# Folding the two frequency blocks before the last inverse transform of a long convolution

### What is the reference?

```python
u = x * v
y = irfft(rfft(u, 2 * S) * rfft(h_filt, 2 * S))[:S]     # S = 12480, per channel
z = x * y                                              # the gate
r = np.maximum(z @ moe_w_in, 0.0)
z = (r * r) @ moe_w_out                                # first layer
h = z @ moe2_w_in
g = np.maximum(h, 0.0) + alpha * np.minimum(h, 0.0)
out = g @ moe2_w_out                                   # second layer
```

### What was edited?

For groups 3 to 15 the 98 rows are ordered as even rows, then odd rows, and the 98 frequencies as two bands of 49. The first and second data block of a group (of 98 partitions each, now holding the two bands) are added and subtracted elementwise first. The sum, times the first table's 49 columns, gives the even rows; the difference, times its other 49 columns, gives the odd rows. Each matmul now stands alone in PSUM (start and stop both true) and has 49 moving columns in place of 98; their number is the same. VectorE makes the sums of groups 3 to 7, GpSimd those of groups 8 to 15 and all differences. TensorE takes both halves of a group in one burst. The sums of groups 3 to 7 use two areas of the third raw weight buffer, later ones one new area, the differences overwrite the imaginary part. ScalarE waits once for the end of group 7 before it writes over the third raw weight buffer.

```diff
+FOLDED = 3
+HALF_R = R // 2
+ROW_ORDER = np.concatenate([np.arange(0, R, 2), np.arange(1, R, 2)])
+BANDS = np.concatenate([np.arange(HALF_R), R + np.arange(HALF_R)])
...
-    SUM_AT = {(1, 1): 16, (1, 2): 17, (1, 6): 18, (1, 15): 19, (2, 2): 20, (2, 7): 21,
-              **{(i, 7 + 4 * n): 16 + 2 * i + n for i in range(3, STATIC + 1) for n in range(2)}}
-    GATE_AT = {(1, 1): 16, (1, 2): 17, (1, 8): 18, (2, 2): 19, (2, 4): 20, (2, 8): 21,
-               **{(i, 8 + 4 * n): 16 + 2 * i + n for i in range(3, STATIC + 1) for n in range(2)}}
+    SUM_AT = {(1, 1): 8, (1, 6): 9, (2, 2): 10, **{(i, 7): 8 + i for i in range(3, STATIC + 1)}}
+    GATE_AT = {(1, 1): 16, (1, 2): 17, (1, 8): 18, (1, 10): 19, (2, 4): 20, (2, 6): 21,
+               **{(i, 8 + 2 * n): 16 + 2 * i + n for i in range(3, STATIC + 1) for n in range(2)}}
...
         def round_0():
             for m in range(ROUND_0):
-                sum_half(pe, m)
+                if m % 2 == 0:
+                    sum_group(pe, m // 2)
...
+                        if short_behind(i) and s == 3:
+                            act.wait_ge(last_done, ROUND_0)
...
     def gpsimd_program(pool):
-        pool.wait_ge(w_out2_loaded, 16)
-        pool.wait_ge(sign_ready, 1)
         for n, at in enumerate(parts):
+            if n == 0:
+                if 2 * FOLDED < ROUND_0:
+                    fold_difference(pool, FOLDED)
+                pool.wait_ge(w_out2_loaded, 16)
+                pool.wait_ge(sign_ready, 1)
             ...
+            if FOLDED + n + 1 < ROUND_0 // 2:
+                fold_difference(pool, FOLDED + n + 1)
         ...
+        for q in range(ROUND_0 // 2, GROUPS):
+            fold_sum(pool, nc.gpsimd, q)
+            fold_difference(pool, q)
...
                     if isinstance(i, int) and i == 0 and s == STEPS - 1:
                         for m in range(PAIRS + 4, ROUND_0):
+                            if m == ROUND_0 - 2:
+                                for q in range(FOLDED, ROUND_0 // 2)[4:]:
+                                    fold_sum(dve, nc.vector, q)
                             gate_half(dve, m)
+                    if isinstance(i, int) and i == 0 and s % 4 == 1:
+                        for q in range(FOLDED, ROUND_0 // 2)[s // 4:s // 4 + 1]:
+                            fold_sum(dve, nc.vector, q)
...
+    def fold_sum(engine, operations, q):
+        b = BUFFER[q]
+        engine.wait_ge(gt_loaded[b], 16 * loads_of(q))
+        if 2 * q < ROUND_0:
+            engine.wait_ge(w_lo_ready, 24)
+            if q - 2 >= FOLDED:
+                engine.wait_ge(last_done, 2 * (q - 1))
+        elif q - 1 >= FOLDED:
+            engine.wait_ge(last_done, 2 * q)
+        operations.tensor_tensor(folded_bands(q)[0], gt_buffers[b][:R, 0], gt_buffers[b][:R, 1], ALU.add
+                                 ).then_inc(sum_folded, 1)
+
+    def fold_difference(pool, q):
+        pool.wait_ge(sum_folded, q - FOLDED + 1)
+        nc.gpsimd.tensor_tensor(folded_bands(q)[1], gt_buffers[BUFFER[q]][:R, 0], gt_buffers[BUFFER[q]][:R, 1],
+                                ALU.subtract).then_inc(difference_folded, 1)
...
+            pe.wait_ge(sum_folded, q - FOLDED + 1)
+            pe.wait_ge(difference_folded, q - FOLDED + 1)
+        for h in (2 * q, 2 * q + 1):
+            ...
             pe.wait_ge(gated, h - 1)
             for n in range(GN):
                 for half in range(2):
-                    last = by_channel_halves(h, half, n, half == 0, half == 1)
-        last.then_inc(last_done, 1)
+                    if q < FOLDED:
+                        last = by_channel_halves(h, gt_buffers[b][:R, half], idft98_sb[:R, half, :R], n, 0,
+                                                 half == 0, half == 1)
+                    else:
+                        at = slice(HALF_R * half, HALF_R * (half + 1))
+                        last = by_channel_halves(h, folded_bands(q)[half], idft98_sb[:R, 0, at], n, HALF_R * half,
+                                                 True, True)
+            last.then_inc(last_done, 1)
```

More of the change, by code:

```diff
@@ L62, in feed_forward @@
     STATIC = 7
-    SUM_AT = {(1, 1): 16, (1, 2): 17, (1, 6): 18, (1, 15): 19, (2, 2): 20, (2, 7): 21,
-              **{(i, 7 + 4 * n): 16 + 2 * i + n for i in range(3, STATIC + 1) for n in range(2)}}
-    GATE_AT = {(1, 1): 16, (1, 2): 17, (1, 8): 18, (2, 2): 19, (2, 4): 20, (2, 8): 21,
-               **{(i, 8 + 4 * n): 16 + 2 * i + n for i in range(3, STATIC + 1) for n in range(2)}}
-    assert sorted(SUM_AT.values()) == sorted(GATE_AT.values()) == list(range(ROUND_0, HALVES))
+    SUM_AT = {(1, 1): 8, (1, 6): 9, (2, 2): 10, **{(i, 7): 8 + i for i in range(3, STATIC + 1)}}
+    GATE_AT = {(1, 1): 16, (1, 2): 17, (1, 8): 18, (1, 10): 19, (2, 4): 20, (2, 6): 21,
+               **{(i, 8 + 2 * n): 16 + 2 * i + n for i in range(3, STATIC + 1) for n in range(2)}}
+    assert sorted(SUM_AT.values()) == list(range(ROUND_0 // 2, GROUPS))
+    assert sorted(GATE_AT.values()) == list(range(ROUND_0, HALVES))
     DRAIN = PAIRS * (NT - 1) - 1
@@ L83, in feed_forward @@
     acc = [ps[:, 4 + k, :] for k in range(2)]
-    first_pass, sum_half, gate_half, load_group, load_first_half, last_done, gated, w_hi_ready, w_lo_ready, alpha_loaded = last_stage
+    first_pass, sum_group, fold_sum, fold_difference, gate_half, load_group, load_first_half, last_done, gated, w_hi_ready, w_lo_ready, alpha_loaded = last_stage
     PIECES = 24
@@ L175, in square_by_act, with late_part @@
         return s in (0, 8, 12) and not (s == 0 and short_behind(i))
-    def late_half(at, i, s):
+    def late_part(at, i, s):
         return [at[i, s]] if isinstance(i, int) and (i, s) in at else []
@@ L256, in one_round @@
                         second_product(1, (s - LAG - 3) // 2 % PAIRS, pair_width(l2)).then_inc(g2_used, 1)
-                for m in late_half(SUM_AT, i, s):
-                    sum_half(pe, m)
+                for q in late_part(SUM_AT, i, s):
+                    sum_group(pe, q)
         def round_0():
             for m in range(ROUND_0):
-                sum_half(pe, m)
+                if m % 2 == 0:
+                    sum_group(pe, m // 2)
                 second, first = m - 6, (m - 3) // 2 if m <= 5 else m - 4
@@ L452, in one_round @@
                         gate_half(dve, s // 2 + 4)
-                    for m in late_half(GATE_AT, i, s):
+                    for m in late_part(GATE_AT, i, s):
                         gate_half(dve, m)
@@ L621, in long_convolution @@
     last_done, gated = sem("last_done"), sem("gated")
+    sum_folded, difference_folded = sem("sum_folded"), sem("difference_folded")
+    folded_0 = mem["w_raw"][2][:R].rearrange("p (b n w) -> p b n w", b=2, n=GN)
+    folded_1 = mem["folded"][:R]
     QUARTER = S // 4
@@ L917, in half_bank, with by_channel_halves @@
         return 2 + h if h < 2 * EARLY_GROUPS else 6 + h % 2
-    def by_channel_halves(h, half, n, start, stop):
-        q, blk = h // 2, h % 2
+    def by_channel_halves(h, data, table, n, first, start, stop):
+        columns, blk = table.shape[-1], h % 2
         for part in range(2):
-            last = nc.tensor.matmul(ps[HALF[part], half_bank(h), P * n:P * n + R],
-                                    gt_buffers[BUFFER[q]][:R, half, n, blk * P + N1 * part:blk * P + N1 * (part + 1)],
-                                    idft98_sb[:R, half, :R], start=start, stop=stop, tile_position=(0, N1 * part))
+            last = nc.tensor.matmul(ps[HALF[part], half_bank(h), P * n + first:P * n + first + columns],
+                                    data[:, n, blk * P + N1 * part:blk * P + N1 * (part + 1)], table,
+                                    start=start, stop=stop, tile_position=(0, N1 * part))
         return last
@@ L929, in half_pass @@
         for n in residues:
-            last = by_channel_halves(h, half, n, half == 0 and n == 0, half == 1 and n == GN - 1)
+            last = by_channel_halves(h, gt_buffers[BUFFER[h // 2]][:R, half], idft98_sb[:R, half, :R], n, 0,
+                                     half == 0 and n == 0, half == 1 and n == GN - 1)
         return last
@@ L945, in first_pass, with folded_bands, sum_group @@
         return half_pass(h, 0, residues)
-    def sum_half(pe, h):
-        q, blk = h // 2, h % 2
+    def folded_bands(q):
+        return [folded_0[:, q % 2] if 2 * q < ROUND_0 else folded_1, gt_buffers[BUFFER[q]][:R, 1]]
+    def fold_sum(engine, operations, q):
[13 more added lines that the diff above has]
+                                ALU.subtract).then_inc(difference_folded, 1)
+    def sum_group(pe, q):
         b = BUFFER[q]
         if q < EARLY_GROUPS:
[L951 to L956, removed]
-        else:
-            if blk == 0:
-                pe.wait_ge(gt_loaded[b], 16 * loads_of(q))
+            pe.wait_ge(half_1_loaded[q], 16 * 2)
+            if q < 2:
+                pe.wait_ge(late_rows_loaded[q], 16)
+                pe.wait_ge(rows_moved, 16 * 4 * DIRECT)
```

(24 more changed lines are left out.)

### What did one profiled run look like?

One profiled execution on the slowest core, in us unless ns is written; L12 is line 12 of the kernel. 1 busy time (PEld: TensorE's weight loads), 2 busy tenths in 40 slices (PEclk: granted clock), 3 DMA queues, 4 the chain that ended last, 5 costly groups with the idle time before them and its releaser, 6 DMA issues.

```text
span 1367.3 us, 20872 instructions
## 1 busy us (share of the span) xinstructions
PE 1359.0 (99%) x7391; PEld 1140.3 (83%) x7391; DVE 1119.2 (82%) x1403; ACT 1123.4 (82%) x1507; POOL 179.6 (13%) x200
## 2 busy tenths in 40 slices
PE   9999999999999999999999999999999999999999
PEld 8988888888888888888888888888888888888887
DVE  6889899578778877887888878888888878887888
ACT  3678888367878877888888888888888888888887
POOL 4547888310000000000000000000000000000000
PEclk9999999999999999999999999999999999999999
DMA  8548996620000000000000000000000000000000
GB/s 266 177 128 255 281 296 213 193 72 30 22 32 8 32 24 9 8 8 1 8 8 9 0 8 8 8 8 1 8 8 8 4 5 9 8 8 0 8 9 15
DMA packets 53550, 75.41 MB, mean 55 GB/s; under 512 B 5317, under 2 KB 37547, under 8 KB 53467
## 3 DMA queue, kind: packets, MB, share of 16 engines
q1 hardware_dynamic: 52299, 73.45, 17.2%
q10 hardware_dynamic: 1104, 0.73, 0.2%
q0 software_dynamic: 64, 0.07, 0.0%
HBM read 54.93 MB, written 19.23 MB: 54 GB/s over the span
## 4 chain that ended last, share of the span: by engine, by line
PE 96%; DMA 1%; DVE 1%; ACT 1%; issue 1%; POOL 0%; SPq 0%; ACTq 0%
PE ps L207 13%; PE ps L222 13%; PE ps L208 13%; PE ps L223 13%; PE ps L209 13%; PE ps L224 13%; PE ps L830 5%; PE ps L869 4%; PE ps L845 3%; PE ps L922 3%; PE ps L853 2%; PE ps L838 2%; PE ps L813 1%; DVE stage L421 0%; DMA a_u<-pos_t 0%
## 5 line engine op out<-in xcount | busy, mean ns | idle before, releaser
L435 DVE TENSOR_TENSOR g_lo<-stage,g_hi 128x1024 fp32r<-128x1024 f32 (+2 forms) x196 | 234.8, 1198 | 161.2 <-ACT g_hi L330 160.7
L207 PE MATMUL ps<-x_hi,w_hi 128*128 128x512 f32 (+2 forms) x800 | 310.6, 388 | 0.0
L222 PE MATMUL ps<-g_hi,w_hi 128*128 128x512 f32 (+2 forms) x800 | 308.9, 386 | 0.4 <-DVE g_lo L431 0.3
L208 PE MATMUL ps<-x_hi,w_lo 128*128 128x512 f32 (+2 forms) x800 | 307.5, 384 | 0.0
L223 PE MATMUL ps<-g_hi,w_lo 128*128 128x512 f32 (+2 forms) x800 | 307.2, 384 | 0.0
L209 PE MATMUL ps<-x_lo,w_hi 128*128 128x512 f32 (+2 forms) x800 | 307.1, 384 | 0.0
L224 PE MATMUL ps<-g_lo,w_hi 128*128 128x512 f32 (+2 forms) x800 | 307.1, 384 | 0.0
L340 ACT ACTIVATE relu<-ps 128x1024 f32<-128x1024 f32 (+2 forms) x200 | 201.6, 1008 | 105.7 <-PE ps L209 103.1
L421 DVE SCALAR_TENSOR_TENSOR stage<-stage,alpha_sb 128x512 f32<-128x512 f32 (+2 forms) x400 | 276.2, 732 | 0.3
L373 ACT ACTIVATE stage<-ps,sign_sb 128x512 f32<-128x512 f32 (+2 forms) x400 | 250.6, 672 | 2.0 <-PE ps L209 0.7
L468 DVE TENSOR_TENSOR g_lo<-g,g_hi 128x1024 fp32r<-128x1024 f32 (+2 forms) x200 | 239.5, 1198 | 12.3 <-ACT g_hi L361 12.2
(11 more groups left out here) (67 smaller groups left out, 1255.8 us busy)
## 6 DMA issues: line engine op xcount, KB each, us to landing
g_dram<-work SPq DMA_DIRECT2D x48, 256.0 KB, 3.6
work<-dft_back SPq DMA_DIRECT2D x66, 128.0 KB, 4.0
gt<-g_dram SPq DMA_DIRECT2D x10, 784.0 KB
gt<-x_seq SPq DMA_DIRECT2D x32, 196.0 KB
work<-v_seq SPq DMA_DIRECT2D x32, 196.0 KB
work<-dft_forward SPq DMA_DIRECT2D x49, 128.0 KB, 4.0
x<-x_gate SPq DMA_DIRECT2D x16, 390.0 KB, 4.9
out_t<-x SPq DMA_DIRECT2D x23, 256.0 KB, 2.0
```

The source lines that it names most:

```text
L207: nc.tensor.matmul(into[:, c, :t], w_hi[k][:, at], x_hi[layer][:, :t], start=True, stop=False)
L208: nc.tensor.matmul(into[:, c, :t], w_lo[k][:, at], x_hi[layer][:, :t], start=False, stop=False)
L222: nc.tensor.matmul(acc[layer][:, :t], w_hi[k][:, at], hi[:, c], start=first, stop=False)
L435: nc.vector.tensor_tensor(lo[:, :, :t], g2[at][:, :, :t], hi[:, :, :t].bitcast(FP32), ALU.subtract).then_inc(g2_lo_ready, 1)
```

### How long did it take before?

| | |
|---|---|
| time, median of 3 runs | 1368.34 us (1368.16 to 1368.71) |
| the profiled execution: time, span | 1369.42 us, 1367.3 us |
| TensorE (PE) busy | 1359.0 us, 99% |
| VectorE (DVE) busy | 1119.2 us, 82% |
| ScalarE (ACT) busy | 1123.4 us, 82% |
| GpSimd (POOL) busy | 179.6 us, 13% |
| granted TensorE clock | 1.00 throughout |

### What was expected?

The prediction took TensorE, 99% busy at full clock, as the limit: 16 us off (12 from columns, 4 from bursts) less 8 us of stalls, so 8 to 9 us faster, 1359.5 us, range 1352 to 1367.

### Faster or slower?

Run time went up by 2.4%.

| | before | after |
|---|---|---|
| time, median | 1368.53 us (4 runs) | 1401.35 us (4 runs, 1400.29 to 1403.45) |
| ratio | | 1.0241, 95% interval 1.0223 to 1.0259 |
| profiled execution, span | 1367.3 us | 1401.5 us |
| mean granted TensorE clock | 1.00 | 0.984 |

The change made the kernel 33 us slower; 9 us faster was forecast, in a range that ended at 1367 us.

What follows compares the result with a forecast made beforehand.

Steps and rivals of the forecast that it cites:

- What a folded group costs TensorE: TensorE's bursts, 13 groups: records 29 ns apart instead of 43, 12 us less; sixteen fewer bursts, 4 us; together 16 us.
- round 0's tighter steps may cost 1 us more: Round 0, folds other than the two priced waits: about 1 us of added cost.
- two waits: TensorE idle before folded groups: about 4 us at group 7, 3 us at group 8.
- A term that was missing: TensorE's clock where the change acts: taken as full, with no cost given for a drop after waits.
- VectorE beside GpSimd: VectorE slowed beside GpSimd: named only in the case for a slower kernel, with no size of its own.
- hidden in later tiles: Later tiles: folds of about 2.6 us on GpSimd or 1.2 us on VectorE cost TensorE no time.
- The pace given: Later tiles: one group per 22 us, given as the time in which folds are hidden.
- The merged burst: Both halves of a group in one burst: sixteen bursts fewer, about 4 us gained.
- The way to the other side: TensorE's bursts: weight load or fixed cost already sets 43 ns, so about 1373 us; chance of slower 0.11.

### Why was the prediction wrong?

The main cause of the 33 us: TensorE stood idle in front of the folded groups of round 0, the first tile, because each group's sum was made too late in VectorE's order. Groups 3 to 6 alone waited 18.1 us, and TensorE's clock fell behind these waits.

**What a folded group costs TensorE: right.** It was said that 98 moving columns set the 43 ns between records, that the weight load would set 29 ns at 49 columns, and that half as many entries into bursts save more, 16 us in all. Measured at full clock: 29 ns, a group 1.2 us cheaper, which would be 15.6 us for 13 groups. That it is the weight load that sets the 29 ns was not tested by itself. With only the five groups of tiles 3 to 7 folded, and no other group merged or folded, the kernel took 1362.63 us, 5.6 us less than before.

**The step that failed: the folds of groups 3 to 6 were taken as hidden ("round 0's tighter steps may cost 1 us more").** The prediction priced two waits, about 4 us at group 7 and 3 us at group 8. They measured 2.67 and 4.64 us, 7.3 in all; that the sum fits is in part luck, since group 8's sum waited not for group 7 alone but for GpSimd, which was busy with the low part of the last weight matrix until about 309.7 us. Groups 3 to 6 measured 2.85, 5.10, 5.05 and 5.06 us: 18.1 us against 1. VectorE runs its program in order, and each of the sums of groups 4 to 6 stood behind the activation of a layer-1 pair whose product TensorE issues only two steps before the group; for group 4 the chain from the end of that product to the group's start is 6.75 us long, with 1.65 us of matmuls to cover it. With the sums of groups 4 to 7 moved one to four steps up in that order, and nothing else changed, the kernel took 1383.16 us: 18.2 of the 33 us came back, in waits and in clock. The trace of before has the product, relu, square, high part and low part of a pair, and the diff shows at which step each sum stands; the prediction followed this chain for group 7 alone.

**A term that was missing: the clock.** Every wait was counted once, as idle time. In the changed kernel the granted clock is 0.71 to 0.77 between 260 and 320 us, and behind each of the waits for a fold TensorE runs at 1.2 GHz, at once or within about 1 us, with 53 ns a record in place of 29. Useless matmuls put into these waits held the clock at 0.91 to 1.00 there and gave 9.1 us back (1392.21 us). By the trace of the changed kernel the term is larger: 33 us, less 31 of added waits, plus 15.6 gained, leaves 17 to 18 us. In the profiled execution with the useless matmuls 15 to 16 us of it are seen: it was 12.6 us shorter, although TensorE reached the late folds earlier and waited 3 us longer. How the rest divides is not settled.

**A term that was named but not priced: VectorE beside GpSimd.** The prediction called folds in later tiles hidden and mentioned a slowed VectorE only for the other side. Additions of the folds' size on GpSimd, put into the kernel before with no use, cost 8.8 us (1377.39 us): a VectorE operation of 1.22 us lasted 3.23 us beside them. TensorE felt it in tile 1 and the first part of tile 2, where pieces of 512 and 256 tokens alternate or have only just ended; in tiles 3 to 7, with both layers at 512 tokens, it waited for nothing. So "hidden in later tiles" was right from tile 3 on and wrong before. With the merged bursts and the fold from group 8 on the kernel took 1380.42 us, with the fold from group 11 on 1369.85 us. The pace given, one group per 22 us, is roughly that of tiles 1 and 2; in tiles 3 to 7 a group comes every 46 to 47 us.

**The merged burst: wrong sign.** It was counted as a gain of 4 us. Alone, with no fold, it took 1371.98 us, 3.4 us more than before, since in round 0 the second half of a group then asks for a gate that VectorE has not made yet (2.9 us of waits). In tiles 3 to 7 it does give 0.4 us per group.

**The way to the other side: wrong reason.** It was said that the time could end at 1373 us if the columns did not set the pace. They did; the kernel was slower because folds were late. No rival in the prediction priced a late fold per group.

### What carries over to other kernels?

Work taken from the bottleneck engine counts only if what prepares it has its place in another engine's order well ahead: for each new hand-over write down the chain from the last product in front of it, once per group, and compare it with what the bottleneck has to do meanwhile. A wait on TensorE can be dearer than its length: here the matmuls behind waits of 3 to 5 us ran at 1.2 GHz for some microseconds. Before GpSimd is given work beside a tightly paced VectorE, time that work alone in the old kernel, unread: here it cost 8.8 us in one placement, and nothing that could be seen in tiles 3 to 7.

### What did the runs show of the hardware that was not expected?

- VectorE and GpSimd stretch each other. A VectorE operation of 1.22 us took 3.23 us beside an addition on GpSimd, and that addition 3.25 us in place of 2.4.
- TensorE's clock fell to 1.2 GHz after idle times of about 3 to 5 us, and the length of the wait alone does not decide it. In the kernel before 1.77 us in front of one transfer left it at full clock. In the kernel with groups 11 to 15 folded and all bursts merged (1369.85 us) it was 0.50 from 254 to 256 us behind a wait of 1.65 us, and 0.50 from 268 to 270 us behind one of 1.62 us.
- 2.4 us more on VectorE itself hurt more in tiles 3 to 7 than 4.8 us on GpSimd (1370.40 against 1362.63 us), although VectorE is about 83% busy there. The folds on VectorE stood in front of a low part that TensorE needed, and each tile became 1.55 us longer, of which 1.3 us are recorded as a wait. On GpSimd the same folds left no wait.
